# Down products of the first batch's second expert as seven block products, with the weight sums on VectorE

**Trace summary.** One profiled execution on the slowest core, in us unless ns is written; L12 is line 12 of the kernel. 1 busy time (PEld: TensorE's weight loads), 2 busy tenths in 40 slices (PEclk: granted clock), 3 DMA queues, 4 the chain that ended last, 5 costly groups with the idle time before them and its releaser, 6 DMA issues.

```text
span 779.7 us, 14361 instructions
## 1 busy us (share of the span) xinstructions
PE 773.7 (99%) x4738; PEld 752.3 (96%) x4738; DVE 494.0 (63%) x1067; ACT 341.1 (44%) x733; POOL 547.3 (70%) x512
## 2 busy tenths in 40 slices
PE   9999999999999999999999999999999999999998
PEld 8788889999999999999999999999999999999998
DVE  6888878414524623634888769358569569687752
ACT  5678784425422531532544427227227227333320
POOL 3589998698893894798598748848848848943330
PEclk9999999999999999999999999999999999999999
DMA  9935547767774585665359992582581581448783
GB/s 324 381 117 208 184 176 304 273 252 291 267 303 159 204 322 190 222 249 238 120 230 378 345 385 94 159 284 66 165 280 64 163 288 60 138 166 305 260 256 113
DMA packets 70764, 175.12 MB, mean 225 GB/s; under 512 B 8080, under 2 KB 23584, under 8 KB 70688
## 3 DMA queue, kind: packets, MB, share of 16 engines
q1 hardware_dynamic: 68176, 168.74, 60.6%
q10 hardware_dynamic: 2448, 5.38, 2.0%
q0 software_dynamic: 64, 0.03, 0.1%
HBM read 115.89 MB, written 58.22 MB: 223 GB/s over the span
## 4 chain that ended last, share of the span: by engine, by line
PE 94%; DVE 2%; ACT 2%; DMA 1%; issue 1%; SPq 0%; ACTq 0%; DVEq 0%
PE bank L50 29%; PE bank L51 29%; PE bank L52 29%; PE bank L667 2%; PE bank L684 2%; PE bank L655 2%; ACT pr L531 1%; DMA al<-splits 1%; PE bank L243 1%; DVE pr L600 0%; PE bank L257 0%; DVE bias L429 0%; DVE pt L564 0%; ACT pt L557 0%; DVE bl L1489 0%
## 5 line engine op out<-in xcount | busy, mean ns | idle before, releaser
L50 PE MATMUL bank<-bh,ah 128*128 128x384 f32 x672 | 225.2, 335 | 0.9 <-DVE bl L1489 0.9
L52 PE MATMUL bank<-bh,al 128*128 128x384 f32 x672 | 224.6, 334 | 0.0
L51 PE MATMUL bank<-bl,ah 128*128 128x384 f32 x672 | 224.5, 334 | 0.0
L50 PEld LDWEIGHTS bank<-bh,ah 128*128 128x128 f32 x672 | 126.1, 188 | 2.1 <-issue 1.7
L51 PEld LDWEIGHTS bank<-bl,ah 128*128 128x128 f32 x672 | 126.1, 188 | 0.0
L52 PEld LDWEIGHTS bank<-bh,al 128*128 128x128 f32 x672 | 126.1, 188 | 0.0
L50 PE MATMUL bank<-sh,ah 128*128 128x384 f32 (+1 forms) x340 | 113.3, 333 | 0.2
L52 PE MATMUL bank<-sh,al 128*128 128x384 f32 (+1 forms) x340 | 113.1, 333 | 0.0
L51 PE MATMUL bank<-sl,ah 128*128 128x384 f32 (+1 forms) x340 | 113.1, 333 | 0.0
L50 PE MATMUL bank<-hh,w2h 128*128 128x384 f32 x256 | 85.5, 334 | 0.0
L51 PE MATMUL bank<-hl,w2h 128*128 128x384 f32 x256 | 85.5, 334 | 0.0
(11 more groups left out here) (193 smaller groups left out, 1594.7 us busy)
## 6 DMA issues: line engine op xcount, KB each, us to landing
raw<-weights SPq DMA_DIRECT2D x56, 512.0 KB, 3.6
splits<-ah SPq DMA_DIRECT2D x28, 896.0 KB, 4.2
splits<-al SPq DMA_DIRECT2D x28, 896.0 KB, 6.3
ah<-splits SPq DMA_DIRECT2D x96, 256.0 KB, 4.0
al<-splits SPq DMA_DIRECT2D x96, 256.0 KB, 4.9
k<-k SPq DMA_DIRECT2D x8, 704.0 KB, 5.3
v<-v SPq DMA_DIRECT2D x8, 704.0 KB, 4.5
ah<-splits SPq DMA_DIRECT2D x32, 128.0 KB, 4.3
```

The source lines that it names most:

```text
L50: nc.tensor.matmul(out, wh, xh, start=start, stop=False, skip_group_check=adds_on)
L51: nc.tensor.matmul(out, wh, xl, start=False, stop=False, skip_group_check=adds_on)
L52: return nc.tensor.matmul(out, wl, xh, start=False, stop=stop, skip_group_check=adds_on)
```

**Starting point.**

| | before |
|---|---|
| time, median of 3 runs | 781.03 us (780.78 to 781.14) |
| the profiled execution's own time | 781.49 us |
| its span | 779.7 us |
| TensorE busy (PE) | 773.7 us, 99% |
| VectorE busy (DVE) | 494.0 us, 63% |
| ScalarE busy (ACT) | 341.1 us, 44% |
| GpSimd busy (POOL) | 547.3 us, 70% |
| granted TensorE clock | 0.999 |

**Reference program.**

```python
def _moe_ref(x, domain_probs, w1, w2):          # x: 1536 x 512, w1: 4 x 512 x 1024, w2: 4 x 1024 x 512
    p = domain_probs / (domain_probs.sum(-1, keepdims=True) + 1e-09)
    out = np.zeros((N, D), dtype=np.float32)
    for e in range(E):
        h = np.maximum(x @ w1[e], 0.0)
        out += p[:, e:e + 1] * (h @ w2[e])
    return out

x = _moe_ref(x=attention, **moe_kwargs)
a, b = x @ m_w1, x @ m_w2
return (a * b @ m_w3) @ m_w_out
```

**Patch.** The second expert (QE = 1) of the first batch gets its down products as two blocks of seven block products over four steps, like the second batch's experts. Its rectified token sums are kept and split as there. Four pieces of down weights (numbered -4 to -1) are loaded in place of its four plain ones; their sums are made by VectorE, between its other work, and split by ScalarE and GpSimd into the three slots. The sums of the pieces of the following expert's four groups are made by VectorE too: the first between the drains of the second down block, the second at the start of that expert, ahead of `add_u2`, and the third and fourth behind `add_u2` of its first and second group; the second expert's fold piece is split later, in the following expert. VectorE drains the down blocks into x with the gates. The other hunks renumber semaphore counts and slots. The core of the diff:

```diff
 PER_EXPERT = KH + 2 * DOWNS
 RING0 = UPS + E
+QE = 1
+Q0 = QE * KF // 2
...
+QUAD_PARTS = tuple((m, p) for m in range(2 * DOWNS) for p in ((0, 2, 1, 3) if m == 0 else range(len(PARTS))))
...
+            if e == QE:
+                order += [("up", g + 3)] + [("down", j - QUADS) for j in range(QUADS)]
+                order += [("up", g + 4), ("up", g + 5), ("up", g + 6)]
+                continue
+            if e == QE + 1:
+                order += [("up", g + 3)] + [("out", n + j) for j in range(4)] + [("fold", QE)]
+            elif e:
                 order += [("out", n), ("out", n + 1), ("up", g + 3), ("out", n + 2), ("out", n + 3)]
...
-    def up_sums(self, pool, r):
-
-        nc = self.nc
+    def up_sums(self, eng, r, on=None):
+
+        on = self.nc.gpsimd if on is None else on
         a11, a12, a22, a21, s1, s2, s4 = self.up_quarters(r)
-        self.wait_raw(pool, *self.user(r))
+        self.wait_raw(eng, *self.user(r))
         if r:
-            pool.wait_ge(self.a_sum_low, r)
-        nc.gpsimd.tensor_tensor(s1, a21, a22, ALU.add).then_inc(self.a_step, 1)
-        pool.wait_ge(self.a_step, 4 * r + 1)
+            eng.wait_ge(self.a_sum_low, r)
+        if r == self.QUAD_RING:
+            eng.wait_ge(self.dn_low, self.part_count(-2, 3))
+        on.tensor_tensor(s1, a21, a22, ALU.add).then_inc(self.a_step, 1)
+        eng.wait_ge(self.a_step, 4 * r + 1)
         from_, less = (a11, a21) if self.user(r)[0] == "up" else (a21, a11)
-        nc.gpsimd.tensor_tensor(a21, from_, less, ALU.subtract).then_inc(self.a_step, 1)
-        nc.gpsimd.tensor_tensor(s2, s1, a11, ALU.subtract).then_inc(self.a_step, 1)
-        pool.wait_ge(self.a_step, 4 * r + 3)
-        nc.gpsimd.tensor_tensor(s4, a12, s2, ALU.subtract).then_inc(self.a_step, 1)
+        on.tensor_tensor(a21, from_, less, ALU.subtract).then_inc(self.a_step, 1)
+        on.tensor_tensor(s2, s1, a11, ALU.subtract).then_inc(self.a_step, 1)
+        eng.wait_ge(self.a_step, 4 * r + 3)
+        on.tensor_tensor(s4, a12, s2, ALU.subtract).then_inc(self.a_step, 1)
 
     def up_high(self, act, r):
...
+    def wait_quad_product(self, act, r, p):
+        if self.QUAD_RING <= r < self.QUAD_RING + 3:
+            act.wait_ge(self.dn_product, self.dn_count((r - self.QUAD_RING + 1) // 2 - DOWNS, p))
...
+        if n == -4:
+            eng.wait_ge(self.drained, 8 * QE)
+        elif n == -3:
+            eng.wait_ge(self.a_sum_low, self.QUAD_RING)
+        elif n == -2:
+            eng.wait_ge(self.dn_low, self.part_count(-3, 3))
+        elif n == -1:
+            eng.wait_ge(self.t_low, self.low_count(Q0 + KH - 1, T3))
+            eng.wait_ge(self.t_made, self.t_count(Q0 + KH - 1, T4))
...
+    def quad_expert(self, pe):
+        for i in range(Q0, Q0 + KH):
+            if i > Q0:
+                self.product4(pe, i - 1)
+                self.product3(pe, i - 1)
+            else:
+                self.product1(pe, i)
+            self.product6(pe, i)
+            self.product5(pe, i)
+            self.product2(pe, i)
+            self.product7(pe, i)
+            if i < Q0 + KH - 1:
+                self.product1(pe, i + 1)
+        self.down_groups(pe, -1, Q0 + KH - 1)
 
...
+    def quad_scalar(self, act):
+        between = ((), ()), ((), ()), (QUAD_PARTS[0:2], QUAD_PARTS[2:4]), (QUAD_PARTS[4:5], QUAD_PARTS[5:8])
+        for g in range(KH):
+            i = Q0 + g
+            self.snap(act, i)
+            if g:
+                self.kept_high(act, i - 1, 22)
+                self.kept_high(act, i - 1, 21)
+                self.keep_h11(act, i - 1)
+                if g == 1:
+                    self.up_high(act, self.ring(Q0 + 3))
+                for m, p in between[g][0]:
+                    self.down_high(act, m - QUADS, p)
+                self.sum_high(act, i - 1, T1)
+                self.sum_high(act, i - 1, T2)
+            self.kept_high(act, i, 11)
+            if g:
+                self.sum_high(act, i - 1, T3)
+                self.sum_high(act, i - 1, T4)
+            for m, p in between[g][1]:
+                self.down_high(act, m - QUADS, p)
+        self.kept_high(act, i, 22)
+        self.kept_high(act, i, 21)
+        self.keep_h11(act, i)
+        self.gate_load(act, QE)
+        self.down_snap(act, -DOWNS)
+        for b in (T1, T2, T3, T4):
+            self.sum_high(act, i, b)
+        for m, p in QUAD_PARTS[8:]:
+            self.down_high(act, m - QUADS, p)
+        self.down_snap(act, 1 - DOWNS)
+        for n in range(2):
+            self.up_high(act, self.QUAD_RING + n)
+
...
+    def quad_gpsimd(self, pool):
+        r = self.ring(Q0 + 3)
+        self.up_sums(pool, r)
+        self.up_low(pool, r)
+        self.sums_low(pool, Q0, T1, T2, T3)
+        self.parts_low(pool, -1, 0, 2)
+        self.sums_low(pool, Q0 + 1, T1, T2, T3)
+        self.parts_low(pool, -1, 2, 5)
+        self.sums_low(pool, Q0 + 2, T1, T2, T3)
+        self.parts_low(pool, -1, 5, 8)
+        self.sums_low(pool, Q0 + 3, T2, T1, T3)
+        self.parts_low(pool, -1, 8, 16)
+        for n in range(2):
+            self.up_low(pool, self.QUAD_RING + n)
...
+    def later_gpsimd(self, pool):
+        n, i0 = QE + 1, Q0 + KH
+        self.up_low(pool, self.ring(i0 + 2))
+        self.up_low(pool, self.ring(i0 + 3))
+        for j in range(4):
+            self.out_low(pool, "out", 4 * n + j)
+        self.fold_split(pool, QE)
+        self.fold_split(pool, n)
+        for g in range(4, 7):
...
+    def drain_group(self, dve, j, c):
+
+        nc, d = self.nc, j + DOWNS
+        half = 0 if c % 10 == 1 else 1
+        gate = self.gate[:, half * TT:(half + 1) * TT]
+        to = x_block(d + (DOWNS if c > 20 else 0), half)
+        to = self.x[:, to:to + TT]
+        bank = self.bank[{11: 3 * d, 21: 3 * d + 1, 12: 3 * d + 2, 22: 6 + d}[c]][:, 0:TT]
+        if c == 11:
+            dve.wait_ge(self.gate_loaded, 16 * (QE + 1))
+            dve.wait_ge(self.dn_product, self.dn_count(j, 2))
+        else:
+            dve.wait_ge(self.dn_sum, self.sum_count(j, f"c{c}"))
+        nc.vector.tensor_tensor(bank, bank, gate, ALU.mult).then_inc(self.dn_scaled, 1)
+        dve.wait_ge(self.dn_scaled, 8 * (QE - 1) + 4 * d + DRAINS.index(c) + 1)
+        dve.wait_ge(self.drained, 8 * QE)
+        nc.vector.tensor_tensor(to, bank, to, ALU.add).then_inc(self.drained, 1)
 
...
+    def down_sums_dve(self, dve, n):
+        self.down_s1_s3(dve, self.nc.vector, n)
+        self.down_s2_s4(dve, self.nc.vector, n)
+
+    def quad_vector(self, dve):
+        self.add_u2(dve, Q0)
+        self.down_sums_dve(dve, -4)
+        self.kept_sums(dve, Q0, True)
+        self.kept_sums(dve, Q0 + 1, True)
+        self.down_sums_dve(dve, -3)
+        self.kept_sums(dve, Q0 + 2, True)
+        self.kept_sums(dve, Q0 + 3, False)
+        self.t4_split_low(dve, Q0 + 3)
+        self.down_sums_dve(dve, -2)
+        for j in (-2, -1):
+            self.down_sum(dve, j, "u2")
+            self.drain_group(dve, j, 11)
+            self.down_sum(dve, j, "u3")
+            if j == -2:
+                self.down_sums_dve(dve, -1)
+            self.down_sum(dve, j, "c22")
+            self.drain_group(dve, j, 22)
+            if j == -1:
+                self.up_sums(dve, self.QUAD_RING, self.nc.vector)
+            self.down_sum(dve, j, "c21")
+            self.drain_group(dve, j, 21)
+            self.down_sum(dve, j, "c12")
+            self.drain_group(dve, j, 12)
+
     def expert_vector(self, dve, n):
...
+        if n == QE:
+            self.quad_vector(dve)
+            return
...
         for g in range(4):
             if g:
                 self.group_tail(dve, i0 + g - 1)
+            if n == QE + 1 and g == 0:
+                self.up_sums(dve, self.ring(i0 + 1), self.nc.vector)
             if n or g > 1:
                 self.add_u2(dve, i0 + g)
+            if n == QE + 1 and g < 2:
+                self.up_sums(dve, self.ring(i0 + g + 2), self.nc.vector)
             if n or g != 1:
                 if g:
...
```

More of the change, by code:

```diff
@@ L1259, in user @@
             e, g = divmod(r, 5)
+            if e < E and 5 * QE + 4 <= r < 5 * QE + 9:
+                return ("up", r - QE) if r < 5 * QE + 8 else ("fold", QE)
             return ("up", r - E) if e >= E else ("up", 4 * e + g) if g < 4 else ("fold", e)
@@ L1267, in user, with stored_before, kept_group @@
         return ("up", UPS + KH * E + f) if f < KF else ("last", (1, f - KF))
+    QUAD_RING = 5 * QE + 4
     @staticmethod
     def slot_at(r):
-        return (r + 2) % 3
+        return (r + 2 + (QUADS if r >= 5 * QE + 4 else 0)) % 3
+    def stored_before(self, s, r):
+        return 32 * sum(self.slot_at(q) == s for q in range(r))
+    @staticmethod
+    def kept_group(i):
+        return i % UPS < 4 * E and (i >= UPS or i // KH == QE)
     def slot(self, i):
@@ L1278, in slot_down @@
         e, j = divmod(n, 2 * DOWNS)
-        return (RING1 + PER_EXPERT * e + KH + j + 2) % 3
+        if n < 0:
+            return (5 * QE + 4 + j + 2) % 3
```

(55 more changed lines are left out.)

125 lines of the change are left out of this document (79 added, 46 removed).

**Effect.** Run time went up by 2.0%.

The kernel with the change takes 796.97 us (median of 4 runs, 796.25 to 797.97) against 781.09 us of before: ratio 1.0203 (95% interval 1.019 to 1.0216), so 15.9 us slower.

What follows compares the result with a forecast made beforehand. The prediction took TensorE to bound the kernel where the change acts. Its terms, -4.1 + 3 + 3 + 4.8 = +6.7 us, less a little for overlapping waits, gave 786.5 us, range 780 to 792.

Steps and rivals of the forecast that it cites:

- three waits of 3, 3 and 4.8 us: TensorE waits for u3 and u2 in the second expert, at the next expert's start, and before its first group's product 4.
- the price of VectorE's sums: A 128x256 sum costs VectorE about a third of its 1.73 us 128x768 sum: 0.58 us, 2.3 us a piece.
- The 24 matmuls less: Second expert's down stage: 168 matmuls instead of 192; the 24 removed, 0.172 us each, save 4.1 us, all on the path.
- The down pieces' sums: Up part of the second expert: three pieces' sums (6.9 us) can't be fully hidden; TensorE waits some 3 us.
- VectorE is the limit of the up part: Second expert's up part: VectorE's 13 operations per group take 7.3 us, as much as TensorE's 7.2 us.
- At the third expert's start TensorE waits 3 us for the first split: Slots come free only as the seven products end; 2.4 us until product 1, about 3 us with product 6.
- A further 4.8 us before product 4 of the first group: Next expert's first group: the next group's split and four more sums take 10 us against 30 matmuls' 5.2 us.
- The other side: Sums fit VectorE's idle time, splits come in time, the whole 4.1 us shows: 777 us; chance of faster 0.15.

**Why the prediction was wrong: right in its direction, a third of the size.**

The forecast was slower, by 5.4 us, to 786.5 us (780 to 792); the kernel became 15.9 us slower, to 797.0 us. In the two experts where the change acts 17.3 us were added. The forecast sum had three waits of 3, 3 and 4.8 us, 10.8 us together; measured were 12.6 us. That these lie so near is luck, since the first was 4.7 us too small and the last 2.7 us too large. Beside the waits stand 5.7 us of matmuls at half the clock and 1.7 us for the restarts behind the waits, which the sum left out. Two steps failed: the price of VectorE's sums, and these two terms put at nothing.

- **The 24 matmuls less are worth 4.1 us.** Right. The trace has 24 records fewer at a step of 0.173 us, 4.2 us, and with the causes of waiting taken away (the next expert's sums on GpSimd, the down sums left out, the token parts first) the kernel took 779.2 us, below the 781.0 us of before, and its two experts 2.8 us less.
- **The down pieces' sums cost about 3 us of waiting inside the second expert.** The right place, but the term was mis-sized, and it is the main cause: TensorE waited 1.2 + 4.4 + 2.1 = 7.7 us there. The step that failed is the price of a sum. It was taken as 0.58 us, a third of a 768-column sum, 2.3 us a piece and 6.9 us for the three pieces ahead of these waits; they took 11.5 us. The piece that led to the 4.4 us wait took 4.8 us, each sum 1.1 to 1.4 us, because GpSimd was at work at the same time; with GpSimd idle the same operation takes 0.42 us. Narrowed to one column, three of that piece's four sums still took 0.84 to 0.93 us and ended when a GpSimd operation ended. These sums read two operands in SBUF, while VectorE's other operations, with one in PSUM, took 0.55 us beside the same GpSimd work. The Trainium skill lists in "GPSIMD Engine Reference", Specifications, that GpSimd's SBUF interfaces are shared with VectorE and contended by VectorE instructions with two SBUF inputs; the traces agree. With these sixteen sums left out the kernel went from 791.2 to 780.2 us (the next expert's sums being on GpSimd in both): 11.0 us, for 13.8 us of VectorE's time.
- **VectorE is the limit of the up part, with 7.3 us of work for each group against TensorE's 7.2 us.** Only in part. The 13 operations ahead of the 4.4 us wait took 6.6 us without the sums and the idle time between them, so there was less room missing than forecast. But VectorE was also idle for 2.9 us, because GpSimd split the fourth group's weights ahead of the token sums' low parts and so held back by 4.4 us ScalarE's copy of a product, on which VectorE's next sums build. The prediction left this chain out. With GpSimd's order turned round the kernel gained 3.8 us (791.2 to 787.4) while the sums were there, and 1.0 us (780.2 to 779.2, with intervals that still overlap) without them: a lesser cause, which matters because the sums leave no slack behind it.
- **At the third expert's start TensorE waits 3 us for the first split.** The size was right, 2.4 + 0.5 = 2.9 us, and so was the place of the sums, behind the drain of the c22 result of the second down block; the reason given for that place was not. The prediction said that the slots for the split weights come free only as the seven products end. With the same sums on GpSimd the split was ready 5.8 us before TensorE needed it, and there was no wait. So the slots did not hold it: VectorE's fixed order put the sums at 247.0 us, while GpSimd was idle from 236 to 249 us.
- **A further 4.8 us before product 4 of the first group.** Only 2.1 us. With GpSimd idle, waiting for them, the sums took 1.7 us a piece instead of 2.3 us, and TensorE, which made 11 slow steps before this point, used up some 1.6 us of the wait by them (an estimate, 11 * 0.147 us). Putting all the following expert's sums on GpSimd took both this wait and the one before it away and gained 5.8 us (797.0 to 791.2).
- **The clock.** Left out altogether. Four stretches at half the clock, each with a wait of 2.1 to 4.4 us, added 39 * (0.32 - 0.173) = 5.7 us of slower steps. It is real but worth less than it shows: with matmuls put into the waits so that the clock stayed full, the kernel took 796.6 us, 0.4 us less, and its two experts 2.7 us less, since other waits on VectorE and ScalarE took the place of the slow steps. Three further executions of the changed kernel had about half as much time at half speed (granted clock 0.995 to 0.996 instead of 0.991) and took 796.25 to 797.97 us all the same. The clock comes and goes with the waits: where they were removed the four stretches went too.
- **The other side (777 us, the sums fit into VectorE's idle time).** In the orders tried they fit on neither engine. With all of them on GpSimd the kernel took 788.4 us, with new waits of 3.0 us for ScalarE, held up by GpSimd, and 3.4 us for the down pieces' parts.

The main cause: in the second expert VectorE now makes twenty 128x256 sums of SBUF operands, sixteen of them of the down weights, mostly while GpSimd is at work on SBUF too, and TensorE waits for VectorE's next results; those sixteen make 11.0 us of the loss with the waits and the clock behind them, the following expert's sums in VectorE's late order 5.8 us, GpSimd's order 1.0 us, the first two to within about 1 us. With all three taken away the kernel is at 797.0 - 11.0 - 5.8 - 1.0 = 779.2 us, and the matmuls saved show. The parts are counted in the order next expert's sums, down sums, GpSimd's order; with GpSimd's order turned round before the down sums are left out, it makes 3.8 us and they make 8.2 us.

No run separates, within the 11.0 us, VectorE's own work in the sums from its waiting for GpSimd. What the traces show is that both are large: the sixteen sums took 13.7 us in the changed kernel, at the 1.7 us a piece measured with GpSimd idle they would take 6.8 us (an estimate), and narrowed to one column, with next to no work of their own, they still took 9.6 us and the kernel gained only 3.3 us.

Open is why a wait of 2.1 us was followed by half speed in the changed kernel and not in the run with the order turned round. The time at half speed also differs between executions of one and the same kernel, so which waits are followed by it is not settled by one trace. Not tried was a mixed share-out, with some of the down pieces' sums on GpSimd and the others on VectorE.

**What to carry to other kernels.**

Price an operation that one engine takes over by what it costs beside the engine that will be at work then, not by its width: look in the profile for the same kind of operands in a stretch in which both are busy. Where buffers or products free something late, look for the first moment at which each input is there and which engine is idle then; the place of an operation in one engine's fixed order can cost more than the operation. And when a chain of waits is estimated, give waits as long as these (2.1 to 4.4 us) a cost of their own behind them, for the restart and for the clock, but don't add it up unseen, since the next wait may swallow it.

**What the runs showed of the hardware.**

- A VectorE sum of 128x1 with both inputs in SBUF took 0.15 us as one GpSimd operation gave way to the next, and the three beside it 0.84 to 0.93 us during one, ending with it. One of 128x256 took 0.42 us with GpSimd idle and up to 1.5 us beside it; VectorE operations with an input in PSUM took 0.55 us either way.
- TensorE went to half the clock in or just behind waits of 2.1 to 4.4 us, for 3.4 us, and with the waits of 3.0 and 3.4 us of the run with all sums on GpSimd for 6.8 us; one of 3.1 us, with the order turned round, also for 6.8 us; not behind waits of 1.2 us or less, and not behind one of 2.1 us in that same run. Matmuls of 128 columns put into the waits kept it at 2.4 GHz.
- A restart behind a wait cost 0.2 to 0.5 us more than the idle time that the profile shows: from 201.65 to 206.37 us the gap is 4.72 us with 4.38 us of waiting, 0.17 us more than a step, and behind the six waits the next start came 0.25 to 0.48 us later instead of 0.173.
